# Loads of x in two parts through a ring of four, weights split in the first feed-forward tile, and nine more units of batch 2's transform ahead of it

## The edit

- `load_x` issues two DMAs, rows 0 to 79 and rows 80 to 93, into a ring of four instead of three (`X_RING`); the load of unit s + 4 stands ahead of the store of unit s. The first constant, `dft`, is loaded in the same two parts. `idft`, its split and its rest move from ahead of the first units to behind a few of them; the splits of the mixing weights and the tables and the loads of the tables move by two steps or fewer, and the biases are loaded at unit 8 instead of behind the first pair loads.
- Three units of batch 2 (`S_MID`) run right behind the 16 of batch 1, ahead of the pairs. Six more (`S_LATE`) run behind the pairs, between the inverse's stores and the first inverse units, with the loads and splits of these inverse units among them. Tile 0 keeps the remaining seven, at steps 1 to 7. Batches 3 and 4 keep their places.
- The weight chunks leave the pairs. The first two are loaded late in the pairs (k = 13 and 16) and split around the six late units. Chunk m/2 + 2 is loaded by SyncE at the even steps m of tile 0, behind that step's store and load of x, and split at the same step on ACT, VectorE and POOL.
- VectorE waits for the biases at k = 1 of the pairs, ahead of the first use, instead of ahead of all of them.

```diff
+S_MID, S_LATE = 3, 6
+S_EARLY = S_HEAD + S_MID + S_LATE
+X_RING = 4
 def s_unit(f, m):
-    at = f % 6 * STEPS + m - 1
-    return S_HEAD * (f // 6 + 1) + at if f < TILES - 6 and 0 <= at < S_HEAD else None
+    s = max(S_HEAD * (f // 6 + 1), S_EARLY) + f % 6 * STEPS + m - 1
+    return s if f < TILES - 6 and f % 6 * STEPS + m >= 1 and s < S_HEAD * (f // 6 + 2) else None
...
-                if s >= 3:
-                    sp.wait_ge(x_lo_done, s - 2)
+                if s >= X_RING:
+                    sp.wait_ge(x_lo_done, s - X_RING + 1)
-                sp.dma_start(x_raw[:, s % 3, :]..., x_v[:, g, b:b + 2, :]).then_inc(x_loaded[s % 3], 16)
+                for low, high in ((0, 80), (80, NA)):
+                    sp.dma_start(x_raw[low:high, s % X_RING, :]...,
+                                 x_v[low:high, g, b:b + 2, :]).then_inc(x_loaded[s % X_RING], 16)
...
 # SyncE, ahead of the pairs
-            for s in range(S_HEAD):
+            for s in range(S_HEAD + S_MID):
+                load_x(s + X_RING)
                 store_fwd(s)
-                load_x(s + 3)
+                if s == 1:
+                    sp.dma_start(idft_raw[:, :], idft).then_inc(idft_loaded, 16)
...
 # SyncE, in and behind the pairs
-                if k >= 0 and k % 3 == 2 and k < PAIRS:
-                    load_ffw(k // 3 + 2)
+                if k in (13, 16):
+                    load_ffw(k // 3 - 4)
...
-            for v in TILE_BPAIRS[0]:
-                load_back(v)
+            for n in range(S_LATE):
+                s = S_HEAD + S_MID + n
+                load_x(s + X_RING)
+                store_fwd(s)
+                if n in (1, 2, 4):
+                    load_back(n // 2)
...
 # SyncE, tiles
+                    if f == 0 and m % 2 == 0:
+                        load_ffw(m // 2 + 2)
...
 # ACT, behind the pairs and in the tiles
+            split_win(0)
+            for n in range(S_LATE):
+                copy_fwd(S_HEAD + S_MID + n)
+                if n in (3, 4, 5):
+                    split_back(n - 3)
+            split_win(1)
+            for u in range(I_HEAD):
                 split_y(u)
...
+                    if f == 0 and m % 2 == 0 and m // 2 + 2 < CHUNKS:
+                        split_win(m // 2 + 2)
...
 # VectorE, behind the pairs
+            copy_wout(0)
+            for n in range(S_LATE):
+                split_x(S_HEAD + S_MID + n, True)
+                if n in (3, 4, 5):
+                    dve.wait_ge(back_hi_done, n - 2)
+                    rest(back_lo[...], back_raw[...], back_hi[...]).then_inc(back_lo_done, 1)
+            copy_wout(1)
+            for u in range(I_HEAD):
                 rest_y(u)
...
 # POOL
+            for w in range(2):
+                rest_ffw(w)
...
+                    if f == 0 and m % 2 == 0 and m // 2 + 2 < CHUNKS:
+                        rest_ffw(m // 2 + 2)
```

More of the change, by code:

```diff
@@ L159, in mixer_kernel @@
             sem(n) for n in ("dft_loaded", "idft_loaded", "mixw_loaded", "bias_loaded", "slope_loaded"))
-        x_loaded = [sem(f"x_loaded_{k}") for k in range(3)]
+        x_loaded = [sem(f"x_loaded_{k}") for k in range(X_RING)]
         fwd_stored = [sem(f"fwd_stored_{k}") for k in range(3)]
@@ L293, in _ @@
                                  ).then_inc(mixw_loaded, 16)
-                if s in (8, 10):
-                    load_table(s // 2 - 4)
+                if s == 8:
+                    for c, v in enumerate((b_r, b_i)):
+                        sp.dma_start(bias[64 * c:64 * c + 64, :],
+                                     v.rearrange("(o e) -> o e", o=1).to_broadcast([64, DIM])).then_inc(bias_loaded, 16)
+                if s in (10, 12):
+                    load_table(s // 2 - 5)
             for p in range(6):
                 load_pair(p)
[L298 to L302, removed]
             with nc.allow_non_contiguous_dma(reason="the slopes, one per hidden unit, go onto partitions"):
@@ L489, in _ @@
                     mixing(k)
+            for s in range(S_HEAD + S_MID, S_EARLY):
+                forward1(s)
             pe.wait_ge(const_split, 2)
@@ L596, in split_win @@
                                ACT.Copy).then_inc(win_hi_done, 1)
-            act.wait_ge(dft_loaded, 16)
+            act.wait_ge(dft_loaded, 32)
             act.activation(dft_hi[:, :], dft_raw[:, :], ACT.Copy).then_inc(hi_const, 1)
-            act.wait_ge(idft_loaded, 16)
-            act.activation(idft_parts[:, 0, :], idft_raw[:, :], ACT.Copy).then_inc(hi_const, 1)
-            for s in range(S_HEAD):
+            for s in range(S_HEAD + S_MID):
                 copy_fwd(s)
-                if s == 12:
+                if s == 3:
+                    act.wait_ge(idft_loaded, 16)
+                    act.activation(idft_parts[:, 0, :], idft_raw[:, :], ACT.Copy).then_inc(hi_const, 1)
+                if s == 10:
                     act.wait_ge(mixw_loaded, 32)
@@ L760, in _ @@
             rest(dft_lo[:, :], dft_raw[:, :], dft_hi[:, :]).then_inc(const_split, 1)
-            for s in range(S_HEAD):
+            for s in range(S_HEAD + S_MID):
                 split_x(s, True)
-                if s == 2:
+                if s == 6:
                     dve.wait_ge(hi_const, 2)
@@ L777, in _ @@
                     rest_pair(k + 3)
[L778 to L789, removed]
+            copy_wout(0)
[3 more added lines that the diff above has]
+                    dve.wait_ge(back_hi_done, n - 2)
+                    rest(back_lo[:, (n - 3) % 2, :], back_raw[:, (n - 3) % 2, :],
+                         back_hi[:, (n - 3) % 2, :]).then_inc(back_lo_done, 1)
+            copy_wout(1)
+            for u in range(I_HEAD):
                 rest_y(u)
@@ L845, in rest_x @@
                 pool.wait_ge(x_hi_done, s + 1)
-                rest(x_lo[:, s % 2, :], x_raw[:, s % 3, :], x_hi[:, s % 2, :]).then_inc(x_lo_done, 1)
+                rest(x_lo[:, s % 2, :], x_raw[:, s % X_RING, :], x_hi[:, s % 2, :]).then_inc(x_lo_done, 1)
             def rest_back(v):
```

47 lines of the change are left out of this document (25 added, 22 removed).

## The computation

```python
X = rfft(x, axis=1); Xr, Xi = X.real, X.imag
Yr = Xr @ w_r - Xi @ w_i + b_r
Yi = Xr @ w_i + Xi @ w_r + b_i
Y  = sign(Y) * max(abs(Y) - 0.01, 0)        # real and imaginary parts, each by itself
y  = irfft(Y, n=3008, axis=1).reshape(12032, 256)
h  = y @ w_in                                # w_in [256, 2048]
g  = max(h, 0) + alpha * min(h, 0)
out = g @ w_out                              # w_out [2048, 256]
```

## Where the time went without the edit

| | |
|---|---|
| median of three runs | 1566.69 us |
| the profiled execution | 1567.18 us |
| its span, first to last instruction | 1565.4 us |
| mean granted TensorE clock | 0.984 of full |
| TensorE, matmuls | 1420.5 us busy, 91% |
| VectorE | 959.6 us, 61% |
| ScalarE | 694.1 us, 44% |
| GpSimd | 291.1 us, 19% |
| moved by DMA | 93.91 MB, 60 GB/s |

### One profiled run, no edit

How to read it: one execution, slowest core, us unless ns; L and a number is a source line. 1 busy time by engine, 2 the same in 40 slices (tenths; PEclk the granted TensorE clock), 3 DMA queues, 4 the chain that set the end, 5 groups by cost and what they waited for, 6 DMA issues and landing times.

```text
span 1565.4 us, 21827 instructions
## 1 busy us (share of the span) xinstructions
PE 1420.5 (91%) x7184; PEld 1194.2 (76%) x7184; DVE 959.6 (61%) x1878; ACT 694.1 (44%) x1580; POOL 291.1 (19%) x290
## 2 busy tenths in 40 slices
PE   2357689999999998999999998999999999999997
PEld 1157567788888876788888876788888888888886
DVE  2248644677776554577777554577777555555554
ACT  1135444445454444445555444455555444444442
POOL 0036333212120123212211013212221010010100
PEclk9999889999999999999999999999999999999999
DMA  2344322221211113322211103313211100111100
GB/s 75 110 136 141 122 67 97 71 70 47 80 46 48 29 55 101 81 63 58 73 53 46 38 26 105 92 43 78 56 51 41 36 19 16 24 29 29 19 14 14
DMA packets 160943, 93.91 MB, mean 60 GB/s; under 512 B 109120, under 2 KB 138432, under 8 KB 160832
## 3 DMA queue, kind: packets, MB, share of 16 engines
q1 hardware_dynamic: 160832, 92.53, 21.3%
HBM read 55.00 MB, written 37.49 MB: 59 GB/s over the span
## 4 chain that ended last, share of the span: by engine, by line
PE 72%; DMA 11%; DVE 7%; SPq 3%; issue 2%; ACT 2%; POOL 2%; DVEq 0%; ACTq 0%
PE out_ps L353 30%; PE h_ps L353 28%; PE work_ps L353 10%; DMA x_raw<-in_x_dram 7%; PE work_ps L439 2%; SPq L278 2%; POOL x_lo L827 1%; DMA back_raw<-inv_scratch 1%; PE work_ps L387 1%; DVE turned L756 1%; PE work_ps L440 1%; DVE shrunk L712 1%; DVE g_raw L736 1%; DMA idft_raw<-in_idft_dram 1%; ACT negpart L582 1%
## 5 line engine op out<-in xcount | busy, mean ns | idle before, releaser
L736 DVE SCALAR_TENSOR_TENSOR g_raw<-negpart,keep,h_ps 128x502 f32<-128x502 f32 (+1 forms) x384 | 282.6, 736 | 405.0 <-ACT negpart L582 402.6
L582 ACT ACTIVATE negpart<-h_ps 128x502 f32<-128x502 f32 (+1 forms) x384 | 226.0, 589 | 520.5 <-PE h_ps L353 518.1
L353 PE MATMUL out_ps<-g_hi,wout_hi 128*128 128x502 f32 (+1 forms) x768 | 311.9, 406 | 6.4 <-DVE g_lo L671 4.8
L353 PE MATMUL h_ps<-y_lo,win_hi 128*128 128x502 f32 (+1 forms) x768 | 302.2, 393 | 0.0
L353 PE MATMUL h_ps<-y_hi,win_hi 128*128 128x502 f32 (+1 forms) x768 | 301.0, 392 | 1.2 <-DVE y_lo L727 1.2
L353 PE MATMUL out_ps<-g_hi,wout_lo 128*128 128x502 f32 (+1 forms) x768 | 299.2, 390 | 0.0
L353 PE MATMUL out_ps<-g_lo,wout_hi 128*128 128x502 f32 (+1 forms) x768 | 298.9, 389 | 0.0
L353 PE MATMUL h_ps<-y_hi,win_lo 128*128 128x502 f32 (+1 forms) x768 | 298.9, 389 | 0.0
L671 DVE TENSOR_TENSOR g_lo<-g_raw,g_hi 128x502 fp32r<-128x502 f32 (+1 forms) x384 | 269.8, 702 | 0.1
L591 ACT ACTIVATE g_hi<-g_raw 128x502 fp32r<-128x502 f32 (+1 forms) x384 | 235.9, 614 | 0.7 <-DVE g_raw L736 0.3
L353 PEld LDWEIGHTS out_ps<-g_hi,wout_hi 128*128 128x128 f32 x768 | 145.8, 190 | 35.1 <-issue 6.5
(11 more groups left out here) (78 smaller groups left out, 2058.2 us busy)
## 6 DMA issues: line engine op xcount, KB each, us to landing
fwd_scratch<-staging SPq DMA_DIRECT2D x64, 192.0 KB, 5.6
table<-in_twiddles_dram SPq DMA_DIRECT2D x32, 384.0 KB, 3.7
pair_raw<-fwd_scratch SPq DMA_DIRECT2D x96, 128.0 KB, 2.0
inv_scratch<-inv_sb SPq DMA_DIRECT2D x96, 128.0 KB, 1.7
back_raw<-inv_scratch SPq DMA_DIRECT2D x64, 192.0 KB, 2.6
x_raw<-in_x_dram SPq DMA_DIRECT2D x64, 188.0 KB
out_dram<-turned SPq DMA_DIRECT2D x128, 40.0 KB, 2.1
out_dram<-turned SPq DMA_DIRECT2D x64, 48.0 KB, 1.8
```

The lines of the kernel that those rows point to most:

```text
L353: mm = pe.matmul(ps, lhs, rhs, start=(first and n == 0), stop=(last and n == len(terms) - 1), **kw)
L582: act.activation(negpart[:, q % 2, 0:size], h_ps[:, q % 2, 0:size], ACT.Relu, scale=-1.0).then_inc(negpart_done, 1)
L736: dve.scalar_tensor_tensor(g_raw[:, q % 2, 0:size], negpart[:, q % 2, 0:size], keep[:, m:m + 1], h_ps[:, q % 2, 0:size], ALU.mult, ALU.add ...
```

## Expected

Waits for loads of x bound the start, VectorE the pairs; TensorE isn't the limit before 204 us. Terms -52.0, -13.7, +7.3, -2.0 and -31.7 sum to -92.1 us: 1475 us, range 1452 to 1502.

## Timing with the edit

The kernel now needs 4.6% less time.

The changed kernel takes **1493.7 us** (median of four runs, 1493.1 to 1494.5) against 1566.6 for the kernel before on the same chip; the ratio is 0.954, with an interval of 0.952 to 0.955. I had said 1475, in a range of 1452 to 1502. The profiled execution took 1494.5 us with a span of 1492.7 us, against a span of 1565.4 us before: 72.7 us less.

The account below looks back on a forecast made before the run.

Parts of the forecast that it names:

- The loads of 94 rows go over few engines.: Start: 94 rows use 2 of 16 DMA engines, parts of 80 and 14 use 16 and 14; x lands in 2.0 to 3.2 us.
- The first rival: Start: the staging ring takes the load's place, stores still landing in 6.3 us, 2.3 us per unit; 1489 us, chance 0.12.
- 8.9 us per three pairs: Pairs of batch 1: without the weight chunk, three pairs take 8.9 instead of 10.62 us; -13.7 us in all.
- Behind the pairs +7.3: Last mixing to first negpart: 31 us instead of 23.75 with six units added, +7.3 us (+2 to +12).
- the others 1.4 each, three splits of the inverse's input 0.7 each: Behind the pairs: VectorE's time after the first three of six units, putting the last copy at 19.2 us.
- the upper clock: Behind the pairs: TensorE at 2.4 GHz once 6.2 us of idle time are filled, 1.3 us less.
- Tile 0 -2.0: Tile 0: 64 instead of 65.95 us, seven units added and new waits for weight chunks; -2.0 us.
- its upper end (75 us): Tile 0: 75 us if the chunks land late and TensorE's clock falls.
- Tiles 6 and 12 at 58.1 us: Feed-forward tiles that keep 15 units: 58.1 us each instead of 68.8 and 70.3, so -10.7 and -12.2.
- rival 4: Loads faster, but POOL's rest and the transposes hold tiles 6 and 12; part 5 shrinks to -9, 1498 us, chance 0.06.
- Tiles 1 and 7: Later tiles: to become like tile 13 (56.5 us), without late loads and stores before the pairs; -3.6 and -5.2 us.
- the largest term: Start and first transform: first mixing at 45.2 instead of 97.22 us, -52.0 us (-60 to -39).

Follow-up runs that it names:

- whole loads: The changed kernel with each load of x as one DMA of 94 rows again, all else kept: 1594.7 us, ratio 1.017.
- halves of 47: The changed kernel with the loads of x in two parts of 47 and 47 rows instead of 80 and 14: 1820.8 us, ratio 1.163.
- nine ahead: The changed kernel with all nine early units of batch 2 ahead of the pairs and none behind them: 1488.6 us, ratio 0.950.
- The cast's move: The changed kernel with VectorE's cast of the next x ahead of the rest of g in the tiles' steps: 1487.8 us, ratio 0.950.

## Afterwards

### Why the prediction was right, and where it was wrong

- *The loads of 94 rows go over few engines.* Right, and shown by whole loads, halves of 47 and the busy shares. I took 1.5 us per unit and 3 us for the moved steps, 1.67 per unit in all; it was 1.72. The first rival, stores that go on landing in 6.3 us, didn't come: 3.6 us. The first cast came at 4.04 us for 4.2, the first mixing at 46.5 for 45.2.
- *8.9 us per three pairs.* Right: 67.6 for 69 us. The subtract stays at 0.42 us in all pairs.
- *Behind the pairs +7.3.* Too small, it was +12.4: the step that failed is "the others 1.4 each, three splits of the inverse's input 0.7 each". (With the 11 us ahead of them these add up to 17.3, not to the 19.2 that I wrote.) The first three units were through at 11.1 us as forecast. But I added engine times where the order of the streams makes a circle: the last two copies each came 4.6 us behind the one before, and the first split of y began 25.3 us behind the last mixing instead of 22. Another 1.5 us lie behind that, 10.9 instead of 9.3, and there I had counted on the upper clock because the idle time was filled. It was the lower one from 120.2 us to the end of the stretch: 502-column matmuls are 0.42 us apart at 150 us. Before it fell TensorE had gone from the pairs' dense matmuls to groups of three with idle times of 1.5 and 0.8 us between them. With no unit in this stretch (nine ahead) its clock column reads 0.59, with six 0.58, so filling it changed nothing here.
- *Tile 0 -2.0.* It was +5.0. The mechanism is the one foreseen, with TensorE waiting at x's rest in steps 2 and 4 most of all. Two sizes were off. I had waits of 1.8, 4.3 and 4.3 us for x and 1.8 for the late g, 12.2 in all; they were 1.6, 2.0, 5.4 and 4.4 for x and 2.1 for g, 15.6. And TensorE's own work took 55.1 us instead of 51.2, since the clock column of the tile reads 0.90, a loss that my sum had at nothing and only its upper end (75 us) allowed for. In step 2 VectorE's cast of x, 1.5 us beside POOL's pass instead of 0.42, ended 0.3 us behind that pass; that was not in my sum either. Removing the wait for the load gave 14.9.
- *Tiles 6 and 12 at 58.1 us.* They last 62.6. This is part of what rival 4 said (POOL's rest and the transposes hold these tiles): it left nothing of their 22.9 us, 13.9 came. Behind the loads stood the chain negpart, g, rest of g, cast, POOL's rest, by 4.2 us in 8 waits, one of them, 1.2 us, behind the transposes. The cast's move shows it, with 59.8. Tiles 1 and 7 went a little further than forecast.
- *The whole.* Three terms were short, together 21 us (5.1, 7.0, 9.0), the others gave 1.7 more than forecast: -72.7 instead of -92.1, inside the range since the start, the largest term, was right. What I had not asked is what the split alone would be worth. It gives as much as the whole change; the rest, -21.7 in two stretches and +22.7 in two others, comes to nothing.

### What to carry to other kernels

Look at the row count of every DMA first: one that has no large divisor up to 16 goes over few engines. Here cutting the loads so that each part has one gave 73 us by itself, while the deeper ring and the earlier issue, with the constants moved, gave 6 us up to the sixteenth unit without the cut, and with it 11.6 up to the first mixing. Work moved into a gap fills it only if the order of each engine's stream doesn't tie it to what the gap waits for, and a load must be issued a full landing time ahead of the first of several queues that wait for it. Test the parts of a change one by one, since here one line carried the gain and hid that the others cancelled.

### What the runs showed of the hardware

Through the start TensorE ran at the lower of its two levels, 1.2 GHz, and its matmuls were busy for 28.1 of 44 us. 512-column matmuls are 0.43 us apart there, and 256-column ones go from 0.21 to 0.12 us apart at 51.97 us, where the trace has the first entry of the clock:

```profile
6.27 0.63 PE L365 MATMUL work_ps<-x_hi,dft_lo 94*96 94x512 f32 x1
6.69 0.63 PE L365 MATMUL work_ps<-x_hi,dft_hi 94*96 94x512 f32 x1
...
51.39 0.41 PE L365 MATMUL out_ps<-mixw_lo,spec_hi 128*128 128x256 f32 x1
51.61 0.41 PE L365 MATMUL out_ps<-mixw_hi,spec_lo 128*128 128x256 f32 x1
...
52.01 0.27 PE L365 MATMUL out_ps<-mixw_lo,spec_hi 128*128 128x256 f32 x1
52.13 0.28 PE L365 MATMUL out_ps<-mixw_hi,spec_lo 128*128 128x256 f32 x1
```

The clock column says 1.00 up to there all the same. Before the clock rose, TensorE had been in dense work since 43.9 us. So ahead of the first recorded change the spacing of the matmuls tells the clock, and the column doesn't.

A cast of x on VectorE that starts while POOL is in a pass took 1.2 to 1.8 us instead of 0.42. And behind loads that go over few engines SyncE's own issues take long: in the run with halves of 47 a store took 3.6 us to issue and the two loads of a unit 4.4, in tile 0 of the changed kernel 0.3 and 0.9 to 1.3.
